# Loading q and k of eight groups as rows and turning them on TensorE, and issuing k's strips later

## What was changed

Groups 8 to 15 (units 4 to 7) are now loaded as rows and turned by TensorE, at slot `begun(s, 0)`, into bank 5, which `score` uses as well from group 8 on; VectorE then copies instead of transposing. Groups 16 to 47 keep their strips. For those SyncE issues q's strips where it issued all of them, and k's strips two slots later, behind the load of a row of embeddings.

```diff
--- before.py
+++ after.py
@@ -51,6 +51,7 @@
     NT = T // P
 
     FIRST, SLOTS = 2 * PAIRS, 2 * FC
+    STRIPS = 2 * FIRST
     WIN_COLS = (0, 2 * P, BANK, 2 * BANK, 3 * BANK, F)
 
 
@@ -272,7 +273,7 @@
 
 
         def psT(g):
-            return grouped((5, 0)[g % 2])
+            return grouped((5, 0)[g % 2] if g < FIRST else 5)
 
         def psS(g):
             return grouped((1, 2)[g % 2] if g < FIRST else 5)
@@ -324,7 +325,7 @@
             return (one, 0, GB), (two, GB, 2 * GB)
 
         def loads_of_qk(u):
-            return 8 * len(parts(u))
+            return (8 if 2 * u >= STRIPS else 4) * len(parts(u))
 
         def loads_of_v(u):
             return sum(3 if w % GP == 0 else 2 for w, _, _ in parts(u))
@@ -397,16 +398,15 @@
         def strips(u):
             return qk[buffer_of(u)][:].rearrange("p b h d -> p (b h d)").rearrange("p (x b c d) -> p x b c d", x=2, b=2 * GB, c=2)
 
-        def load_strips(eng, u, loaded):
-
-            for x, rows_of in enumerate((q, k)):
-                for h in range(2):
-                    for half in range(2):
-                        at = 32 * (2 * h + half)
-                        for w, start, end in parts(u):
-                            first_row = (H * (w // GP) + 2 * (u % PAIRS) + h) * S + GT * (w % GP)
-                            strip = bass.AP(rows_of.tensor, first_row * D + 32 * half, [[D, 32], [32 * D, 2 * (end - start)], [1, 32]])
-                            eng.dma_start(strips(u)[at:at + 32, x, start:end, :, :].rearrange("p b c d -> p (b c) d"), strip).then_inc(loaded, 16)
+        def load_strips(eng, u, x, loaded):
+
+            for h in range(2):
+                for half in range(2):
+                    at = 32 * (2 * h + half)
+                    for w, start, end in parts(u):
+                        first_row = (H * (w // GP) + 2 * (u % PAIRS) + h) * S + GT * (w % GP)
+                        strip = bass.AP((q, k)[x].tensor, first_row * D + 32 * half, [[D, 32], [32 * D, 2 * (end - start)], [1, 32]])
+                        eng.dma_start(strips(u)[at:at + 32, x, start:end, :, :].rearrange("p b c d -> p (b c) d"), strip).then_inc(loaded, 16)
 
         def load_q(eng, u, part, loaded):
             load_blocks(eng, q_blocks, qk[buffer_of(u)][0:WINDOW], u, part, loaded)
@@ -432,11 +432,16 @@
         @block.sync
         def _(sp):
             def load_qk_unit(u):
-                if u >= PAIRS + 2:
+                if 2 * u - 2 > STRIPS:
                     sp.wait_ge(qk_evacuated, 2 * u - 2)
                 else:
-                    sp.wait_ge(qk_transposed, 2 * u - 6)
-                load_strips(sp, u, qk_loaded[u % 2])
+                    sp.wait_ge(qk_transposed, 2 * u - 2 if u >= PAIRS + 2 else 2 * u - 6)
+                if 2 * u >= STRIPS:
+                    load_strips(sp, u, 0, qk_loaded[u % 2])
+                    return
+                for part in parts(u):
+                    load_q(sp, u, part, qk_loaded[u % 2])
+                    load_k(sp, u, part, qk_loaded[u % 2])
 
             def load_v_unit(u):
                 wait(sp, attended, 2 * u - 2 if u >= PAIRS + 2 else 2 * u - 6)
@@ -528,6 +533,9 @@
                     store(n - 1)
                 if n > 0 and at % 2 == 0 and 0 <= at // 2 - 1 < E:
                     load_en_row(n - 1, at // 2 - 1)
+                turned = begun(s, 2)
+                if turned is not None and turned % 2 == 1 and STRIPS <= turned + 3 < NG:
+                    load_strips(sp, turned // 2 + 2, 1, qk_loaded[turned // 2 % 2])
             store(NBLK - 1)
 
             sp.wait_ge(planned, 1)
@@ -940,7 +948,7 @@
 
             def evacuate(g):
                 i, hp, u, a = g % 2, pair_of(g), g // 2, g % 2
-                if g < FIRST:
+                if g < STRIPS:
                     dve.wait_ge(qk_transposed, g + 1)
                 elif a == 0:
                     dve.wait_ge(qk_loaded[u % 2], 16 * sum(loads_of_qk(before) for before in earlier(u)))
@@ -1335,9 +1343,14 @@
                 u, a = g // 2, g % 2
                 if g == 0:
                     pe.wait_ge(first_qk_loaded[PAIRS], 64)
+                elif g < FIRST:
+                    pe.wait_ge(first_qk_loaded[u], 64)
+                elif a == 0:
+                    pe.wait_ge(qk_loaded[u % 2], 16 * sum(loads_of_qk(before) for before in earlier(u)))
+                if g < FIRST:
+                    wait(pe, qk_evacuated, g - 1)
                 else:
-                    pe.wait_ge(first_qk_loaded[u], 64)
-                wait(pe, qk_evacuated, g - 1)
+                    pe.wait_ge(maxed, g)
                 for v in range(GB):
                     last = pe.transpose(psT(g)[:, v, :], qk[buffer_of(u)][:, GB * a + v, :, :].rearrange("p h d -> p (h d)"), ident[:])
                 last.then_inc(qk_transposed, 1)
@@ -1410,6 +1423,8 @@
                     transpose_p(g)
                 if (g := begun(s, LAG_SCORE)) is not None:
                     score(g)
+                if (g := begun(s, 0)) is not None and g < STRIPS:
+                    transpose_qk(g)
 
             def products(to, stationary, moving, start, stop):
 
```

## The program it belongs to

```python
attn = window_attention(q, k, v)        # 4 batches, 8 heads, 576 positions, head size 64,
                                        # causal, each position sees the 64 last positions; softmax
x = attn as 2304 rows of 512
h = x @ w_in                            # 512 -> 2048
x = (h - tanh(h)) @ w_out               # 2048 -> 512
logits = unit(x) @ unit(expert_emb).T / tau      # 8 experts
e = argmax(logits); gate = softmax(logits)[e]
out = gate * (relu(x @ w1[e]) @ w2[e])  # 512 -> 1024 -> 512
```

## Baseline

| what | value |
|---|---|
| median of 3 runs | 832.38 us |
| the profiled execution | 835.12 us, its span 833.0 us |
| TensorE matmul busy | 794.6 us, 95% of the span |
| VectorE, ScalarE, GpSimd busy | 472.6, 367.9, 203.0 us |
| DMA packets under 512 B | 111,650 of 138,948 |
| SyncE issues the strips of unit 4 | from 15.79 us, 8 of q in 5.83 us and 8 of k in 3.85 us |
| SyncE issues the strips of unit 5 | from 26.59 us, 8 of q in 4.66 us and 8 of k in 5.49 us |
| SyncE in block 3 | from 244.32 us 8 of q (4.99 us), 8 of k (3.83 us), v; then a row of embeddings at 255.09 us |
| an issue of a row load of q or k | 0.67 us (10 in 6.69 us at the start) |

### Its profile

How to read it: one execution, slowest core, us unless ns; L and a number is a source line. 1 busy time by engine, 2 the same in 40 slices (tenths; PEclk the granted TensorE clock), 3 DMA queues, 4 the chain that set the end, 5 groups by cost and what they waited for, 6 DMA issues and landing times. The chain is left out here.

```text
span 833.0 us, 16101 instructions
## 1 busy us (share of the span) xinstructions
PE 794.6 (95%) x4561; PEld 686.3 (82%) x4562; DVE 472.6 (57%) x1419; ACT 367.9 (44%) x906; POOL 203.0 (24%) x275
## 2 busy tenths in 40 slices
PE   7979999999998999999999999979999999999992
PEld 6868888888887888888888988758888888888872
DVE  7647555775575557755774576825553613426522
ACT  4535554434442454444442324425653624435523
POOL 4447631223122132222232011321111111111111
PEclk9999999999998999999999999999999999999995
DMA  9593322342323123422310530144663416144410
GB/s 178 129 336 57 64 48 64 91 90 63 74 61 71 35 62 106 102 64 62 89 53 1 212 117 1 39 155 142 235 239 126 150 47 232 52 158 175 176 46 18
DMA packets 138948, 87.85 MB, mean 105 GB/s; under 512 B 111650, under 2 KB 112802, under 8 KB 138882
## 3 DMA queue, kind: packets, MB, share of 16 engines
q1 hardware_dynamic: 131042, 74.92, 31.6%
q0 software_dynamic: 4608, 11.32, 4.4%
q10 hardware_dynamic: 3232, 0.79, 0.5%
HBM read 148.68 MB, written 11.46 MB: 192 GB/s over the span
## 5 line engine op out<-in xcount | busy, mean ns | idle before, releaser
L1417 PE MATMUL banks<-xh,win_h 128*128 128x384 f32 x384 | 137.0, 357 | 1.0 <-DVE gf L1050 1.0
L1419 PE MATMUL banks<-xh,win_l 128*128 128x384 f32 x384 | 129.6, 337 | 0.0
L1418 PE MATMUL banks<-xl,win_h 128*128 128x384 f32 x384 | 129.5, 337 | 0.0
L1054 DVE TENSOR_TENSOR gl<-gf,gh 128x384 fp32r<-128x384 f32 x96 | 56.0, 583 | 109.6 <-ACT gh L771 108.0
L1419 PE MATMUL banks<-wout_h,gl 128*128 128x512 f32 x288 | 114.5, 398 | 0.0
L1418 PE MATMUL banks<-wout_l,gh 128*128 128x512 f32 x288 | 114.1, 396 | 0.0
L1417 PE MATMUL banks<-wout_h,gh 128*128 128x512 f32 x288 | 113.4, 394 | 0.0
L771 ACT CAST gh<-gf 128x384 fp32r<-128x384 f32 x96 | 49.2, 512 | 145.3 <-PE banks L1419 84.1
L573 POOL TENSOR_TENSOR sm<-sm,rr 128x384 f32<-128x384 f32 x48 | 48.3, 1007 | 259.9 <-DVE rr L979 259.9
L764 ACT ACTIVATE gf<-banks 128x384 f32<-128x384 f32 x96 | 47.2, 491 | 129.3 <-PE banks L1419 128.7
L1295 DVE TENSOR_TENSOR hTl<-banks,hTh 128x512 fp32r<-128x512 f32 x48 | 31.1, 686 | 94.9 <-ACT hTh L894 94.8
(11 more groups left out here) (226 smaller groups left out, 1480.8 us busy)
## 6 DMA issues: line engine op xcount, KB each, us to landing
w1raw<-in_moe_w_dram SPq DMA_DIRECT2D x100, 512.0 KB
w2raw<-in_moe_w_dram SPq DMA_DIRECT2D x100, 512.0 KB
x2T<-unit_embeddings SPq DMA_DIRECT2D x20, 256.0 KB, 3.6
junk<-unit_embeddings SPq DMA_DIRECT2D x20, 256.0 KB, 3.4
x_rows<-x SPq DMA_DIRECT2D x6, 768.0 KB, 5.6
wout_raw<-in_moe_w_out_dram SPq DMA_DIRECT2D x4, 1024.0 KB, 6.9
win_raw<-in_moe_w_in_dram SPq DMA_DIRECT2D x3, 1024.0 KB, 9.9
vw<-in_v_dram SPq DMA_DIRECT2D x16, 192.0 KB, 3.3
```

The lines of the kernel that those rows point to most:

```text
L1054: dve.tensor_tensor(gl[c % 2][:], gf[c % 2][:], gh[c % 2][:], ALU.subtract).then_inc(g_split, 1)
L1417: pe.matmul(to, sh, mh, start=start, stop=False)
L1418: pe.matmul(to, sh, ml, start=False, stop=False)
L1419: return pe.matmul(to, sl, mh, start=False, stop=stop)
```

## Timing with the edit

The kernel now needs 0.79% less time.

The changed kernel takes 825.28 us (median, 825.16 to 826.18) against 832.24 us of the kernel before, run beside it; the ratio is 0.9921, with a 95% interval from 0.9904 to 0.9937, which is 6.6 us less, and between 5.2 and 8.0. The span of the profiled execution went from 833.0 to 823.2 us. That is 9.8 us, more than the medians give: the profiled execution of before was a long one (835.12 us), that of after is at its median (825.29 us).

The account below looks back on a forecast made before the run. TensorE was taken as the limit, almost always busy from about 36 to 400 us. Sum: 832.4 - 6.2 - 6.6 + 5.0 = 824.6, stated as 825.0 us for leftovers; range 821.0 to 829.5 us.

Parts of the forecast that it names:

- The two stops: TensorE's stops at 47 us (4.64 us) and 260 us (3.68 us), with slow matmuls after: forecast to go, for 6.2 and 6.6 us.
- The rows and their transposes: Added on TensorE for groups 8 to 15: 4.5 us of transposes and perhaps 0.5 us of bank waits, 5.0 us together.
- The stop at 47 us goes, for 6.2 us.: TensorE's stop for GpSimd's normalisation, behind a late w_in load, was to go: 4.64 us plus 1.6 us of slow matmuls.
- The step before it: In SyncE's queue, 8 issues per unit instead of 16 put some 10 us less ahead of w_in's third piece.
- The stop near 260 us goes, for 6.6 us.: With k's strips issued after the row of embeddings, TensorE's stop was to go: 3.68 + 2.9 us, perhaps not quite all.
- the 2.9 us of slow matmuls: Loss forecast from TensorE's 5.8 us at half speed after the stop at 260 us, until 270.09 us.
- The transposes cost 4.5 us and the bank's waits 0.5 us.: On TensorE, 8 groups of 3 transposes were to cost 4.5 us, and waits for the shared bank perhaps 0.5 us.
- Gain of the first part, net.: At the first stop: 6.2 us gained, less 5.0 us for transposes and bank waits.
- The strongest way to the other side: TensorE and VectorE wait mutually at bank 5, about 1 us a group; second stop returns: 838 us. Slower by over 0.2%: 0.07.

## Looking back

### Why the prediction came out right

The forecast was 825.0 us, the measured time 825.28 us. The main cause of the gain: TensorE is busy nearly all the time in the first two products, and stopped for long in only two places; at both, a load that an engine ahead of it needed stood late in SyncE's queue, behind the issues of strips. With nothing changed but the order of issues (one piece of w_in earlier, k's strips later, and no rows) the kernel took 820.34 us, ratio 0.987 (0.9846 to 0.9894), and the waits of TensorE for the normalisation fell from 9.0 to 0.4 us.

The mechanism was as forecast, but that the sum came within 0.3 us is partly luck. The two stops were put at 12.8 us together, and taking both away by order alone gave 10.8 us (8.8 to 12.8, so the forecast is at the edge of the interval). The rows and their transposes were put at 5.0 us, and the changed kernel is 4.2 us above the one with both orders and no rows. The two differences point in opposite directions.

- *The stop at 47 us goes, for 6.2 us.* Right in cause, perhaps a little large. With only the third piece of w_in issued earlier the kernel took 826.28 us (ratio 0.994, 0.9919 to 0.9962), 5.0 us less (3.2 to 6.7). The step before it was mis-sized: the piece was to be issued some 10 us earlier, and was so 7.2 us earlier (32.93 for 40.16 us), because the issue of a row load takes longer than that of a strip: the 32 strips ahead of the piece had taken 19.8 us (0.62 us each), the 16 row loads took 11.4 us (0.71 us each). GpSimd still waited 6.96 us for the piece, where it had waited 10.24 us. That cost nothing, since TensorE only needed what follows from 47 us on.
- *The stop near 260 us goes, for 6.6 us.* Right in cause, too large. With k's strips later and nothing else the kernel took 826.36 us (ratio 0.9943, 0.9925 to 0.9962), 4.7 us less (3.2 to 6.2), and a stop of 0.27 us was left of 3.68; with the rows kept and k's strips put back behind q's it took 830.57 us (0.9988, 0.9969 to 1.0007), and the stop was back with 2.55 us. The term that was too large is above all the 2.9 us of slow matmuls behind the stop. In the execution that the forecast was read from they cost 2.5 us, but in that of the kernel with the w_in piece early a stop of 3.57 us had none behind it, and with k's strips put back it was 2.55 us and some 1.4 us. This stop is the larger part of the change, and the rows have no share in it.
- *The transposes cost 4.5 us and the bank's waits 0.5 us.* The sum was near, its terms were not. At the last of the eight groups the changed kernel is 4.0 us behind the one with both orders and no rows (108.12 for 104.13 us). The waits for bank 5 are 1.7 us, over three times the forecast, though 1.3 us of waits for `kT` went in exchange. Doing the 24 transposes twice cost only 2.1 us, where the busy time of 24 said 4.1 to 4.5. The busy time given for a short matmul overlaps the next one in a full stream (three have 0.49 us, and the next product starts 0.25 us after the first of them); the distance from start to start is nearer to the price.
- *Gain of the first part, net.* 6.2 - 5.0 was forecast as 1.2 us. By the ratio the rows alone gave 1.0 us, with an interval that holds no gain at all (0.6 us longer to 2.6 us shorter). So the rows are a dear way to bring a load forward: they took away a stop worth about 5.0 us and put 4.0 us of work and waits in its place.
- *The strongest way to the other side* was that VectorE and TensorE would wait for each other at every one of the eight groups, and that the second stop would come back at another row. TensorE waited at two of the eight (1.2 and 0.45 us), and no stop came back. The terms given for that outcome add up to 838.7 us, not 838.

The two profiled spans lie 9.8 us apart, the medians 7.0 us. Of the executions that have a trace, the one of before has both stops at their dearest. With the same work until 52 us, another execution had reached group 8 1.55 us earlier (51.10 for 52.65 us), and the slow matmuls behind the second stop, 2.5 us there, were missing in a third. In the 15 later runs of the kernel before, the mean granted clock fell from 0.988 in the shortest (828.0 us) to 0.981 in the longest (833.71 us), and 0.007 of 831 us is 5.8 us, as an estimate of what the lower clock cost. So stretches at the lower clock that come and go can make the whole spread of 5.7 us. Of the 9.8 us, 1.2 lie behind the last group, where the change does nothing; there the traces of these kernels take between 391.4 and 395.0 us. What makes that difference stays open.

The Trainium skill, "TensorE: Matmul & The Clock Gate", section "HAM oscillation — how this bites in real kernels", says that a wait for a transfer can put TensorE's clock back, and that the loss is half of the slow stretch. After the stop of 3.68 us the matmuls ran at about half speed for 5.8 us, at a granted clock of 0.50 from 264 to 270 us (1.2 GHz), and lost about 2.5 us, which agrees; after the stop of 3.57 us the clock stayed at 1.00 (2.4 GHz), so it can happen and need not.

The Trainium skill, "DMA: Bandwidth & Descriptors", section "Issuing engines are not separate DMA queues", says that the time a sequencer takes to initiate a DMA "is usually small relative to the DMA itself". Here one strip of 24 KB took 0.48 us to issue, a quarter of the 1.9 us after which the median one had landed. Eight of them in a row took 3.83 us, twice that landing time, and a load that stands behind them waits for all eight. For such a row of issues "small" does not hold, and the measurement decides.

### What to carry to other kernels

Where one engine is full and stops in a few places only, go to each stop, follow it back to a transfer, and look at what stands ahead of that transfer's issue in its queue; moving one issue can be worth as much as a new layout (5.0 us here, for one exchanged line). Count the price of an issue in the queue, 0.5 to 0.7 us here, and not the bytes alone. Before a stop that one trace shows goes into a sum with its slow matmuls, see whether a second trace has them: here they were 2.5 us in one and none in another. When you add short matmuls to a full stream, take their price from start to start rather than from their busy time, and look for the engine that must leave the bank first.

### What the runs showed of the hardware that was not expected

How long TensorE stops does not tell what follows. After a stop of 4.64 us the stretch at half speed lasted 3.3 us, and after one of 3.68 us 5.8 us; both began at once. After one of 3.73 us (k's strips later and nothing else) it lasted some 3 us and began about 1 us after the stop. After one of 3.57 us (the piece of w_in early and nothing else) there was none. After one of 2.55 us (the changed kernel with k's strips put back behind q's) there was one of some 3 us again, which began about 1 us after the stop, in TensorE's timeline:

```profile
261.99 0.67 PE L1430 MATMUL banks<-xh,win_h 128*128 128x384 f32 x1
262.46 0.52 PE L1431 MATMUL banks<-xl,win_h 128*128 128x384 f32 x1
262.78 0.52 PE L1432 MATMUL banks<-xh,win_l 128*128 128x384 f32 x1
...
265.28 0.34 PE L1431 MATMUL banks<-xl,win_h 128*128 128x384 f32 x1
265.45 0.34 PE L1432 MATMUL banks<-xh,win_l 128*128 128x384 f32 x1
```

From 262.46 to 262.78 us the distance is 0.32 us, from 265.28 on 0.17 us. From group 29 to 31 (the second stop lies between them; by ScalarE's copies) the changed kernel, without this stop, took 20.43 us; with it the others took 6.2 us more (3.68 and 2.5 us of slow matmuls), 3.4 us more (3.57 and none) and 4.0 us more (2.55 and 1.4). So a shorter stop was not always the cheaper one, and what decides whether the clock falls is not shown by these runs.

An issue costs SyncE about the same for half the bytes: where they were shortest, eight strips of 24 KB took 3.82 us and four strips of 48 KB 1.87 us, so 0.48 and 0.47 us each.
